# Attention in a three-stage kernel: the order of TensorE's products within a unit

**Profiler page.** One profiled execution on the slowest core, in us unless ns is written; L12 is line 12 of the kernel. 1 busy time (PEld: TensorE's weight loads), 2 busy tenths in 40 slices (PEclk: granted clock), 3 DMA queues, 4 the chain that ended last, 5 costly groups with the idle time before them and its releaser, 6 DMA issues.

```text
span 1123.6 us, 20317 instructions
## 1 busy us (share of the span) xinstructions
PE 1105.0 (98%) x6371; PEld 915.7 (81%) x6372; DVE 428.5 (38%) x804; ACT 378.3 (34%) x613; POOL 178.3 (16%) x245
## 2 busy tenths in 40 slices
PE   6999999999999999999999999999999999999998
PEld 5888887888888888787888888888888888888886
DVE  3676757433424334431433322322232232223222
ACT  2454435433434446432323212411331141132112
POOL 2444423332221200110001300200030011001000
PEclk9999999999999999999999999999999999999999
DMA  9998824524344533422201200110020001000001
GB/s 211 231 246 222 217 110 163 188 108 131 116 117 143 203 115 120 140 93 96 75 1 38 76 1 1 42 33 0 0 75 0 0 30 45 0 0 38 1 1 38
DMA packets 110996, 97.33 MB, mean 87 GB/s; under 512 B 80832, under 2 KB 86368, under 8 KB 110944
## 3 DMA queue, kind: packets, MB, share of 16 engines
q1 hardware_dynamic: 95680, 61.88, 20.4%
q0 software_dynamic: 8832, 26.81, 7.2%
q10 hardware_dynamic: 6432, 7.96, 2.0%
HBM read 76.41 MB, written 20.22 MB: 86 GB/s over the span
## 4 chain that ended last, share of the span: by engine, by line
PE 95%; DMA 3%; issue 1%; ACT 0%; POOL 0%; DVE 0%; SPq 0%; POOLq 0%; ACTq 0%
PE banks L625 15%; PE bank L701 15%; PE bank L703 15%; PE bank L702 14%; PE bank L598 14%; PE banks L701 3%; PE banks L703 3%; PE banks L702 3%; DMA x_rows<-x_out,slot_idx 3%; PE banks L494 2%; PE bank L508 2%; PE bank L538 1%; PE banks L613 1%; PE bank L589 1%; PE bank L613 1%; PE bank L670 1%
## 5 line engine op out<-in xcount | busy, mean ns | idle before, releaser
L1363 DVE TENSOR_TENSOR gated<-bank,sig 128x512 f32<-128x512 f32 x72 | 49.8, 692 | 357.6 <-ACT sig L989 357.6
L989 ACT ACTIVATE sig<-bank 128x512 f32<-128x512 f32 x72 | 43.1, 598 | 329.0 <-PE bank L703 328.9
L701 PE MATMUL bank<-xh,w1h 128*128 128x512 f32 x384 | 149.4, 389 | 0.0
L702 PE MATMUL bank<-xl,w1h 128*128 128x512 f32 x384 | 149.4, 389 | 0.0
L703 PE MATMUL bank<-xh,w1l 128*128 128x512 f32 x384 | 149.4, 389 | 0.0
L703 PEld LDWEIGHTS bank<-xh,w1l 128*128 128x128 f32 x384 | 72.1, 188 | 15.0
L702 PEld LDWEIGHTS bank<-xl,w1h 128*128 128x128 f32 x384 | 72.1, 188 | 14.9
L701 PEld LDWEIGHTS bank<-xh,w1h 128*128 128x128 f32 x384 | 72.1, 188 | 14.9
L996 ACT ACTIVATE hh<-prod 128x512 fp32r<-128x512 f32 x72 | 45.5, 632 | 110.7 <-DVE prod L1367 110.7
L1560 POOL DMA_INDIRECT out_rows<-x_out,cur_idx x10 | 10.1, 1009 | 382.3 <-ACT x_out L1003 291.4
L1372 DVE TENSOR_TENSOR hl<-prod,hh 128x512 fp32r<-128x512 f32 x72 | 49.9, 693 | 54.2 <-ACT hh L996 54.2
(11 more groups left out here) (240 smaller groups left out, 2148.0 us busy)
## 6 DMA issues: line engine op xcount, KB each, us to landing
stage<-in_moe_w SPq DMA_DIRECT2D x64, 512.0 KB, 5.4
expert_rows<-tile_o ACTq DMA_DIRECT2D x29, 256.0 KB
q_raw<-in_q SPq DMA_DIRECT2D x24, 256.0 KB, 5.4
k_raw<-in_k SPq DMA_DIRECT2D x24, 256.0 KB, 6.2
v_raw<-in_v SPq DMA_DIRECT2D x24, 256.0 KB, 4.3
stage<-in_moe_w_out SPq DMA_DIRECT2D x6, 512.0 KB, 4.1
stage<-in_moe_w_gate SPq DMA_DIRECT2D x5, 512.0 KB
stage<-in_moe_w_val SPq DMA_DIRECT2D x5, 512.0 KB, 5.8
```

Source lines behind the costliest of these rows:

```text
L701: pe.matmul(out_ap, lh, rh, start=first, stop=False)
L702: pe.matmul(out_ap, lh, rl, start=False, stop=False)
L989: nc.scalar.activation(sig[:], bank[GV[f % 2][0]][:, :], ACT.Sigmoid).then_inc(s["sig_done"], 1)
L1363: v3.tensor_tensor(gated[:], bank[GV[f % 2][0]][:, :], sig[:], ALU.mult).then_inc(s["gated_done"], 1)
```

**Old kernel.**

| what | us |
|---|---|
| median time | 1125.27 |
| the profiled execution: its time | 1125.38 |
| its span in the profile | 1123.6 |
| TensorE busy in the span | 1105.0 |
| TensorE busy in 28 to 60 us | 31.32 of 32.00 |
| TensorE busy in 60 to 100 us | 39.94 of 40.00 |
| TensorE busy in 100 to 150 us | 48.37 of 50.00 |
| from one unit's first load for turning q (131.77) to the next one's (137.74) | 5.97 |
| waits of TensorE before turning k for ScalarE's copy of x, 0 to 200 us | 2.2, 4 times, longest 0.7 |
| granted TensorE clock | 1.00 |

**Task.**

```python
def _attn_ref(q, k, v):                       # (4, 8, 768, 64)
    gamma = 1.0 - 2.0 ** (-5.0 - np.arange(H, dtype=np.float32))
    for t in range(S):
        state = gamma[None, :, None, None] * state + np.einsum('bhd,bhe->bhde', k[:, :, t], v[:, :, t])
        y[:, :, t] = scale * np.einsum('bhd,bhde->bhe', q[:, :, t], state)

x = attn_out.transpose(0, 2, 1, 3).reshape(B * S, H * D)   # 3072 rows of 512
# experts
e_idx = np.argmax(x @ w_gate, axis=1)
ye = np.maximum(x[mask] @ w1[e], 0.0) @ w2[e]              # scaled by two gates
# MLP
g = xn @ w_gate;  out = (silu(g) * (xn @ w_val)) @ w_out
```

**Patch.** In a unit's step on TensorE the ranks now stand ahead of the outputs and the state sum ahead of the scores. On VectorE the copy of the state now stands ahead of the mask of the scores. Nothing else differs.

```diff
             def step(u):
                 turn_qk(u)
-                if u:
-                    outputs(u - 1)
                 if u == 2:
                     pe.wait_ge(s["mats_set"], 4)
                 if u > 1:
                     ranks(u - 2)
+                if u:
+                    outputs(u - 1)
+                state_sum(u)
                 scores(u)
                 if u:
                     turn_x(u - 1)
-                state_sum(u)
-                if u:
                     gate_logits(u - 1)
...
                 if u > 1:
                     place(u - 2)
+                copy_state(u)
                 mask_scores(u)
-                copy_state(u)
```

**After the run.** New time over old: 0.9963, so close to no change.

The changed kernel takes 1119.91 us in the median of 7 runs (1118.71 to 1121.26), the kernel before 1124.24 us in runs beside them (1122.6 to 1125.55). The ratio is 0.9963, with a 95% interval of 0.9952 to 0.9975: 4.3 us less. The profiled execution took 1119.85 us.

The account below looks back on a forecast made before the run. TensorE was taken to set the time in attention and after it, so shorter TensorE work shortens the end one for one. 11 - 6 - 1 = 4 us gave 1121.3 us, 1117.5 to 1125.0 at 8 in 10.

Parts of the forecast that it names:

- 11 us from fewer breaks: TensorE in attention: seven breaks at changes of tile form become four, saving 0.50 us a unit, 11 us over 22 units.
- 6 us back for a new wait: Ranks directly behind the loads of turning k wait about 0.3 us a unit for VectorE's one-hot row: 6 us back.
- 1 us back for slow stores: Turning x comes later in a shorter unit, so slow x-row stores delay the transposes of k: another 1 us.
- The loop's length: Loop of logits, choice, ranks, outputs, state sum, scores, logits sets the unit at 5.75 us in place of 5.97.
- 0.05 more by the mask: The mask, now last on VectorE, ends just as the logits do and may add 0.05 us.
- the break behind the ranks: On TensorE, the short rank products drain in about 0.03 us, so the break after them nearly vanishes.
- 22 equal units: The saving of 0.50 us a unit was taken over 22 units, giving 11 us.

**Why the prediction was right, and which terms were off.**

The forecast was 1121.3 us, a sum of 11 us from fewer breaks, 6 us back for a new wait, 1 us back for slow stores, and the measured ratio 0.9963 (4.3 us less, 1119.91 us) lies near it. The mechanism held: fewer breaks gave what was forecast, and the new wait took back what was forecast. That the sum came so close is partly luck. Its terms for the later units promised 5 us and these gave about 2.6; the first two units, which it left out, gave 2.2.

**The main cause.** Attention is bound by TensorE, and in each unit TensorE changed seven times between forms of tiles; the first weight load after a change begins only about when the last product before it is done. The new order has four changes. With the products of two forms put in turns, two changes more in a unit and no wait between them, in a kernel with five changes of form, the time rose by 6.9 us (5.6 by the ratios to the kernel before) and the unit by 0.31 us, with 0.17 us of idle loads at each change: the break belongs to the form. The size of the break goes with the product before it: 0.17 us behind products of 128 columns (0.12 behind the scores), 0.07 behind those of 64, 0.02 behind ranks of 8 (these are bf16, the others float32), and 0.06 to 0.07 where the ranks had been waited for. Of the whole gain, the later units gave about half in this way, net of the new wait, and the first unit's state sum, moved into a wait, the other half. The Trainium skill, page "TensorEngine Tiling (Array Packing)", section "Key Properties", says that "Changing tiling mode (not just tile) drains the TensorE". The trace agrees, with the sizes above.

**What the breaks give.** Forecast 0.50 us a unit, measured 0.46: with the choice of the expert shortened, so that nothing else is waited for, the unit went from 5.97 to 5.51 us. The rest is about what the loads of the state sum grew by: a state sum behind outputs of its own form takes 0.60 us of loads, where it took 0.55 behind a break.

**What is given back.** The ranks moved ahead of the outputs come before VectorE has the one-hot row. The forecast was 0.3 us a unit, and the trace shows 0.30. With VectorE's choice cut to two operations the changed kernel takes 1114.43 us, so the wait costs 5.5 us of what the breaks gave (6.5 by the ratios to the kernel before; the trace of the changed kernel has 5.6 us of such waits). The same cut in a kernel whose ranks stand behind the state sum, and wait for nothing, left its unit at 5.62 us. The ranks' move alone made the kernel slower, 1128.81 us against 1124.48; the state sum's move alone, with the copy of the state on VectorE, gave 1118.45 us, as much as both.

**The loop's length.** The forecast put the unit at 5.75 us, perhaps 0.05 more by the mask; it is 5.83. The mask does not add: VectorE stands ready 0.13 us before the logits end its wait. What adds is the state sum's longer loads, 0.05 us, and the break behind the ranks, which was forecast at 0.03 us and is 0.06 to 0.07 in most units. That order on VectorE matters all the same, since with the copy of the state back behind the mask the unit is 6.03 us and the time 1123.03 us.

**Count of units.** One sum for 22 equal units was too coarse. Of the 21 intervals from the third unit's start to the last one's, 15 are of full units, which gained 0.14 us each. The three whose outputs have no state part gained 0.35 (5.50 to 5.15), and those without a state sum lost 0.20 (5.16 to 5.36 or 5.37 in two of the three), for they had one break to lose and the one-hot wait all the same. Together that is 2.6 us (15 x 0.14 + 3 x 0.35 - 3 x 0.20), where the forecast had 11 - 6 = 5.

**Two terms that the sum did not have right.** The first two units gave 2.2 us, which the forecast left out: the state sum of the first unit fills the time in which scores wait for ScalarE's copy, and TensorE comes to full pace earlier. With only the first unit's state sum moved, the kernel before took 1122.95 us against 1125.11. The first two units take 10.1 to 10.4 us in the nine profiles of kernels with the first state sum ahead and no transposes before it, and 12.6 in both with the old order there; within these groups the full pace comes earlier or later from one execution to the next. And the stores of x rows were forecast to cost 1 us more; the waits of the loads for them ahead of turning k were 3.1 us before and 1.4 after, while four of the experiments, with units of 5.62 to 6.17 us, had none and others up to 2.4. With one profile of each, no trend with the unit's length is to be seen in them, and how much of the difference between the two profiles (5.5 us in span, against 4.3 us between the medians) is due to them stays open. The 2.2 us of the first two units nearly made up for the 2.4 us by which the later units fell short of the forecast; that is luck and no merit of the sum.

**A better place for the ranks** is behind the state sum and ahead of the scores: five breaks, two of them short, and no wait for the one-hot row. That kernel takes 1115.89 us, ratio 0.993 (0.9917 to 0.9944), and still settles ties between experts. Four breaks with the ranks behind the scores gave 1125.63 us, because the gate logits then wait 0.52 us for the rows' places.

**What to carry to other kernels.**

Put products with the same tile form side by side, and let those with few columns stand where a change of form cannot be avoided, since the break is longer the more columns the last product has (0.02 to 0.17 us here). But count breaks and waits together: a small product of that form may need a result that another engine has only just been asked for, and one 0.3 us wait takes back two breaks; give such a product a later place, even at the price of a short break. And count the first units by themselves, where the order of work meets waits that later units don't have.

**What the runs showed of the hardware.**

- The first products of attention took twice their later time (turning k 1.06 against 0.60 us, the scores 2.08 against 1.16), while the row of granted clock for that stretch reads 1.00, the level of 2.4 GHz; the profile of before, 9 to 12 us (PE busy, PEld, DVE, ACT, POOL, granted clock, DMA share, GB/s):

```profile
9.00:12.00 3.00, 1.73 (x16) 1.55 (x16) 0.69 (x1) 1.09 (x2) 1.04 (x1) 1.00 1.39 198
```

- With 24 unused transposes ahead of them, in the kernel with the ranks behind the state sum, the same products had their full pace at once (0.60 us each for turning q and k), so what counts is what TensorE did before. The Trainium skill, page "TensorE: Matmul & The Clock Gate", Part 1, tells of a start at half the clock after idleness. The durations agree, and the granted clock in the row does not show it. The transposes brought no time that the runs show (1116.48 against 1115.89 us, ratios 0.9922 and 0.993), as they ran at about half pace too and put off the first unit's loads from 7.58 to 9.37 us.
- A wait placed ahead of weight loads costs more than the idle time of the products shows: 0.52 us for the loads, 0.31 for the products, where the gate logits waited for VectorE with the ranks put behind the scores.
